# Router logits with the weights stationary in four column groups, then summed and turned by a second matmul

## The chip, the cores and the metric

One core of a Trainium2 chip runs the whole kernel. The metric is the device time of one execution in microseconds (us). A profile is one execution taken by the hardware profiler; its times count from the start of its span.

## The reference

Three layers follow one another; N = 2304 tokens, D = 512.

```python
# attention: q, k, v (4, 8, 576, 64), scores below the row's maximum - tau are dropped
scores = scale * np.matmul(q, k.transpose(0, 1, 3, 2))
...
x = np.ascontiguousarray(attn_out.transpose(0, 2, 1, 3)).reshape(B * S, H * D)
# router of the mixture of 8 experts
logits = x @ w_gate
noise_scale = np.log1p(np.exp(x @ w_noise))
noisy_logits = logits + noise_scale * noise
top2 = np.argpartition(-noisy_logits, 2, axis=1)[:, :2]
...
# each token goes through two experts, relu(x @ w1[e]) @ w2[e], mixed by a softmax of the two logits
# then a dense layer
h = x @ w_in
g = np.where(h > 0.0, h, alpha * (np.exp(np.minimum(h, 0.0)) - 1.0))
return (g @ w_out).astype(np.float32)
```

The change is in `x @ w_gate` and `x @ w_noise`: 2304 rows of 512 against 16 columns (8 experts, gate and noise side by side), in F32.

## The kernel before

The program is written engine by engine, with semaphores between them; the order of each engine's instructions is the order of the code.

**Attention.** Four batches of 40 tiles (8 heads, 5 tiles of 128 rows, the last of a head with 64). TILES is 40, NT is 5. For tile t TensorE's loop in `batch` does, in this order: `scores(t + 2)` (L1009 and L1010: two matmuls of 288 columns for each half, into the tile's two of six PSUM banks), `times_v(t - 2)` (L1033 and L1034: V stationary, 64 columns, going alternately to the upper and the lower 64 partitions of bank 7, O_BANK), and `transpose(t)` (L1018 and L1020: the masked exponentials turned into bank 6 and the middle of bank 7). VectorE's loop does `stats(t + 1)` (L738, L749) and `mask(t)` (L757). ScalarE's does `exp(t + 1)` (L500) and `evict(t)`: it waits for the transposes and for times_v, copies the ot part of bank 7, then pt from bank 6 (both through the helper at L475). `times_v` of the next tile waits for the ot copy, the next transposes for the pt copy. `fold` (L987, `back`) adds the two halves and turns them back to rows; VectorE normalizes them into x_rows (L778).

**The router beside it.** While batch b is in its attention, the router of batch b - 1 runs in the unused columns of the score banks (`beside(t)`, inside `scores(t)`, by `router_beside`). At t = 7 to 16 (X_AT = 7) TensorE transposes x_rows, two blocks of 128 columns a tile (L979); ScalarE copies them to xr_t (L475, named xr_t), which has two buffers. At t = 11, 13, 15, 17, 19 (GATE_AT = X_AT + 4) `gate` makes the 16 logits of 128 rows: four F32 matmuls accumulate in PSUM, the turned x block stationary (128 columns), the weights moving (16 columns). Since `scores(t)` is called two tiles ahead, the first gate stands in the stretch of TensorE's tile 9.

```python
for k in range(KC):
    mm = pe.matmul(g, xr_t[:, j % 2, k, :], wg[:, k, :], start=(k == 0), stop=(k == KC - 1))
```

VectorE copies them to g_sb (L742). From ROUTE_AT = G_DONE - 1 = 18 on, one `router_step` of VectorE follows the mask of each tile, 13 steps: softplus of the noise, both maxima, the mixing weights, and with `ranks` (L961, at RANK_AT = 29) each token's place in its expert's region. ScalarE's `router_logs` and `router_gap` stand behind `evict` at ROUTE_AT and ROUTE_AT + 8, and change the activation table. GpSimd waits for the indices (idx_ready) after head 7's split and scatters x_rows; between scatters it loads the next head and splits q and k into high and low parts (L389, L391).

**The end of the attention.** The last batch's router has nothing beside it: for j = 0 to 4 TensorE transposes x_rows (L1071), ScalarE copies 128x512 (L541), `gate` makes 16 logits in bank 2, VectorE copies all 80 columns (L804), then all steps follow, the scatter, and the first load of the mixture's blocks.

**After it.** 43 blocks of 128 rows go through the experts (L1093 to L1114), then the dense layer runs in 6 groups (L1153 to L1171).

## Time and profile before

| | us |
|---|---|
| median of 3 runs | 1453.25 |
| lowest, highest of them | 1445.9, 1454.02 |
| the profiled execution | 1453.69 |
| its span | 1452.1 |
| attention with the router beside it | up to about 424 |
| the last router's chain | 424 to 462 |
| experts | 462 to 1010 |
| dense layer | 1010 to the end |

The mean granted clock of TensorE is 0.973 of full. PE is TensorE's matmuls, PEld its weight loads, DVE is VectorE, ACT ScalarE, POOL GpSimd. An F32 matmul of the code is recorded as two passes, each with a weight load; F32R ones and transposes as one. In a timeline a run of equal instructions is one row, from the first's start to the last's end, with their count; a row like `128*64 128x128` is 128 rows by 64 columns of stationary data and a moving side of 128 columns. What stands in brackets is how long the engine was idle before, and what released it.

### The profile page before, as it was taken

To read this page: it belongs to the slowest core of one execution; us is meant where nothing else is said; L and a number is where in the kernel's file an instruction comes from. 1 tells how busy PE (TensorE), PEld (TensorE's weight loads), DVE (VectorE), ACT (ScalarE), POOL (GpSimd) and SP (SyncE) were. 2 spreads that over 40 slices of the span, in tenths; PEclk is the share of its full clock that TensorE was granted. 3 is DMA by queue.
4 is the path that set the end of the run, shared out by engine and by line. 5 is a ranking of instruction groups with operands and counts; after the bars stand their busy time and mean duration, and the time that the engine had idled before them with its cause. 6 is when DMAs were issued, how large, how long until landed. Compare 5 with 4: busy or idle time off the path is not lost.

```text
span 1452.1 us, 25559 instructions
## 1 busy us (share of the span) xinstructions
PE 1359.0 (94%) x8296; PEld 1155.0 (80%) x8297; DVE 610.8 (42%) x1471; ACT 538.2 (37%) x1026; POOL 417.8 (29%) x368
## 2 busy tenths in 40 slices
PE   6999999989982999999999999997699999999999
PEld 5878778778771788888888888885589999999898
DVE  6877777876844111111111111111663434343432
ACT  4666666656650222222222222221123232222232
POOL 5442363363322505052341514410531010101000
PEclk9999999999995999999999999999799999999999
DMA  5444355454324526445374645621621010101000
GB/s 173 146 130 144 99 172 149 115 172 133 115 70 139 181 80 238 159 159 184 127 239 148 202 157 158 218 100 45 219 62 65 0 65 0 65 0 65 0 22 22
DMA packets 67531, 171.88 MB, mean 118 GB/s; under 512 B 9232, under 2 KB 13456, under 8 KB 67472
## 3 DMA queue, kind: packets, MB, share of 16 engines
q0 software_dynamic: 25792, 79.70, 17.2%
q1 hardware_dynamic: 27856, 66.23, 14.6%
q10 hardware_dynamic: 13824, 25.17, 5.3%
q8 instruction: 36, 0.59, 0.2%
q14 instruction: 23, 0.19, 0.0%
HBM read 143.51 MB, written 27.53 MB: 118 GB/s over the span
## 4 chain that ended last, share of the span: by engine, by line
PE 88%; DVE 6%; issue 2%; ACT 2%; DMA 1%; ACTq 1%; POOL 1%; DVEq 0%; POOLq 0%
PE ps L1018 6%; PE ps L1093 6%; PE ps L1095 6%; PE ps L1104 6%; PE ps L1106 6%; PE ps L1094 6%; PE ps L1105 5%; PE ps L1033 5%; PE ps L1153 5%; PE ps L1171 4%; PE ps L1154 4%; PE ps L1155 4%; PE ps L1169 4%; PE ps L1170 4%; PE ps L1009 3%; PE ps L1114 2%
## 5 line engine op out<-in xcount | busy, mean ns | idle before, releaser
L361 POOL TENSOR_TENSOR w_lo<-w_raw,w_hi 128x1024 fp32r<-128x1024 f32 x80 | 191.3, 2398 | 176.8 <-DMA w_hi<-chunks 115.1
L875 DVE TENSOR_TENSOR ht_lo<-ps,ht_hi 128x512 fp32r<-128x512 f32 x86 | 55.4, 686 | 259.7 <-ACT ht_hi L475 259.7
L738 DVE TENSOR_REDUCE row_max<-ps 128x1 f32<-128x576 f32 x160 | 120.6, 754 | 86.6 <-PE ps L1010 84.3
L1093 PE MATMUL ps<-w_hi,xb_hi 128*128 x344 | 141.0, 410 | 2.5 <-DVE xb_lo L869 2.5
L500 ACT ACTIVATE e_sb<-ps,stat,exp_scale 128x576 f32<-128x576 f32 x160 | 134.0, 837 | 22.7 <-DVE stat L749 22.6
L1104 PE MATMUL ps<-w_hi,ht_hi 128*128 x344 | 140.0, 407 | 2.5 <-DVE ht_lo L875 2.5
L1095 PE MATMUL ps<-w_hi,xb_lo 128*128 x344 | 137.4, 399 | 0.0
L1153 PE MATMUL ps<-xt_hi,w_hi 128*128 (+1 forms) x384 | 132.9, 346 | 4.4 <-DVE g_raw L919 2.7
L1106 PE MATMUL ps<-w_hi,ht_lo 128*128 x344 | 136.6, 397 | 0.0
L1094 PE MATMUL ps<-w_lo,xb_hi 128*128 x344 | 136.5, 397 | 0.0
L1105 PE MATMUL ps<-w_lo,ht_hi 128*128 x344 | 135.5, 394 | 0.0
L1154 PE MATMUL ps<-xt_lo,w_hi 128*128 (+1 forms) x384 | 130.5, 340 | 0.0
L757 DVE SCALAR_TENSOR_TENSOR p_sb<-ps,stat,e_sb 128x576 f32<-128x576 f32 x160 | 129.6, 810 | 1.7 <-ACT e_sb L500 0.6
L1155 PE MATMUL ps<-xt_hi,w_lo 128*128 (+1 forms) x384 | 129.9, 338 | 0.0
L1009 PE MATMUL ps<-k_hi,q_pair 128*128 128x288 f32 x320 | 106.0, 347 | 12.2 <-POOL q_pair L391 12.2
L1018 PE MATMUL ps<-ident,p_sb 128*128 128x128 f32 x640 | 108.3, 293 | 9.6 <-DVE p_sb L757 9.1
L869 DVE TENSOR_TENSOR xb_lo<-ps,xb_hi 128x512 fp32r<-128x512 f32 x44 | 30.4, 692 | 204.7 <-ACT xb_hi L475 204.7
L1169 PE MATMUL ps<-w_hi,g_hi 128*128 128x512 f32 x288 | 114.1, 396 | 2.4 <-DVE g_lo L925 2.4
L1171 PE MATMUL ps<-w_hi,g_lo 128*128 128x512 f32 x288 | 114.3, 397 | 0.0
L1170 PE MATMUL ps<-w_lo,g_hi 128*128 128x512 f32 x288 | 113.1, 393 | 0.0
L1033 PE MATMUL ps<-pt,v_sb 128*64 128x128 f32 (+1 forms) x1280 | 100.2, 278 | 12.1 <-ACT ot L475 12.1
L475 ACT ACTIVATE ot<-ps 128x256 f32<-128x256 f32 (+1 forms) x162 | 61.7, 381 | 129.2 <-PE ps L1020 128.4
(177 smaller groups left out, 2542.7 us busy)
## 6 DMA issues: line engine op xcount, KB each, us to landing
w_raw<-chunks SPq DMA_DIRECT2D x80, 512.0 KB, 3.5
w_hi<-chunks POOLq DMA_DIRECT2D x16, 2048.0 KB, 12.3
xb<-x_routed ACTq DMA_DIRECT2D x45, 256.0 KB, 3.2
y_routed<-y_sb ACTq DMA_DIRECT2D x43, 256.0 KB, 2.4
k_raw<-k SPq DMA_DIRECT2D x32, 288.0 KB, 3.1
q_pair<-q POOLq DMA_DIRECT2D x32, 288.0 KB, 3.7
k_hi<-k POOLq DMA_DIRECT2D x32, 288.0 KB, 4.6
w_hi<-chunks POOLq DMA_DIRECT2D x16, 512.0 KB, 6.3
```

Of the source, the lines that this page charges most:

```text
L361: nc.gpsimd.tensor_tensor(w_lo[:, col], w_raw[:, s, :], w_hi[:, col].bitcast(F32), ALU.subtract).then_inc(sm["chunk_lo"], 1)
L1018: pe.transpose(ps[:, T_BANK, k * P:(k + 1) * P], p_sb[:, t % 2, k * P:(k + 1) * P], ident[:, :])
L1033: pe.matmul(halves[a], v_sb[:, h % 2, k, :], pt[:, t % 2, k, 0:r], start=(k % 2 == 0), stop=(k == 3))
L1093: pe.matmul(ps[:, 1 + n, :], xb_hi[:, k, :], w_hi[:, at], start=(k == 0), stop=False)
L1094: pe.matmul(ps[:, 1 + n, :], xb_hi[:, k, :], w_lo[:, at], start=False, stop=False)
L1095: mm = pe.matmul(ps[:, 1 + n, :], xb_lo[:, k, :], w_hi[:, at], start=False, stop=(k == KC - 1))
L1104: pe.matmul(ps[:, 5, :], ht_hi[:, k, :], w_hi[:, at], start=(k == 0), stop=False)
L1105: pe.matmul(ps[:, 5, :], ht_hi[:, k, :], w_lo[:, at], start=False, stop=False)
L1106: mm = pe.matmul(ps[:, 5, :], ht_lo[:, k, :], w_hi[:, at], start=False, stop=(k == FC - 1))
L1153: pe.matmul(bank, w_hi[:, w], xt_hi[:, at], start=(k == 0), stop=False)
L1154: pe.matmul(bank, w_hi[:, w], xt_lo[:, at], start=False, stop=False)
L1155: mm = pe.matmul(bank, w_lo[:, w], xt_hi[:, at], start=False, stop=(k == KC - 1))
```

## The change

The roles in the gate's matmuls are swapped. Each of the four blocks of weights is stationary, padded by zeros from 16 to 32 columns (GP = 32), and the turned x block moves, 128 columns. Each of the four writes its own 32 partitions of a 128x128 place, without accumulating: `gate_parts`, at times_v's tiles 9, 11, 13, 15, 17 (PART_AT = X_AT + 2), between `times_v` and `transpose`, into columns 256 to 383 of bank 7. In those tiles ScalarE's `evict` copies the place to gate_t before its ot copy. The new `gate` is one matmul with gate_t stationary and gate_sum moving: gate_sum (128x16, built once by VectorE from the identity) adds the four groups and so turns the result to rows. It stands where `gate` stood, two tiles later: GATE_AT is 13, G_DONE 21, RANK_AT 31, ROUTE_AT 20. At the end of the attention the parts go to banks 4 and 5, each copied by ScalarE behind the xr_t copy of the next block. xr_t's buffer is freed by the parts. The host adds the zeros to the weights (32 KB more).

```diff
--- before.py
+++ after.py
@@ -84,7 +84,8 @@
         ident = sb("ident", [P, P], F32)
         before = sb("before", [P, P], BF16)
         ones = sb("ones", [P, P], BF16)
-        wg = sb("wg", [P, KC, 2 * NE], F32)
+        GP = P // KC
+        wg = sb("wg", [P, KC, GP], F32)
         noise_sb = sb("noise_sb", [P, NB, NT, NE], F32)
         prefer = sb("prefer", [P, NT, NE], F32)
         valid = sb("valid", [P, NT, NE], F32)
@@ -123,6 +124,8 @@
         pt = sb("pt", [P, 2, KB, P], F32, a)
         ot = sb("ot", [P, NT + 2, P], F32, a)
         fold = sb("fold", [P, DH], F32, a)
+        gate_t = sb("gate_t", [P, NT, P], F32, a)
+        gate_sum = sb("gate_sum", [P, 2 * NE], F32, a)
         e_sb = sb("e_sb", [P, 2, S], F32, a)
         p_sb = sb("p_sb", [P, 2, NT * P], F32, a)
         x_rows = [sb(f"x_rows{i}", [P, NT, D], F32, a) for i in range(2)]
@@ -229,14 +232,15 @@
 
 
         X_AT = 7
-        GATE_AT = X_AT + 4
+        PART_AT = X_AT + 2
+        GATE_AT = PART_AT + 4
         G_DONE = GATE_AT + 2 * (NT - 1)
         RANK_AT = G_DONE + 10
         ROUTE_AT = G_DONE - 1
 
         names = """carried const0 consts ld_const tau_ld chain exp_less_1
             raw_loaded split_done qk_done max_done inverted stat_done exp_done mask_done pt_done ev_done pv_done o_done
-            xt_tp xt_ev gate_done g_copied z_neg z_exp z_ln gap_ready gap_exp taken_done rank_done rank_read
+            xt_tp xt_ev part_done gate_ev gate_done g_copied z_neg z_exp z_ln gap_ready gap_exp taken_done rank_done rank_read
             idx_ready scattered pad_ready padded tab_done
             chunk_lo x_loaded xt_done xhi_done xlo_done s1_done relu_done ht_done hhi_done hlo_done
             s2_done y_ev y_stored ot_last
@@ -494,7 +498,7 @@
                     if route and 0 <= i < 2 * NT:
                         if i % 2 == 0 and i >= 4:
 
-                            act.wait_ge(sm["gate_done"], CREDIT + (b - 1) * NT + i // 2 - 1)
+                            act.wait_ge(sm["part_done"], CREDIT + (b - 1) * NT + i // 2 - 1)
                         copy(xr_t[:, (i // 2) % 2, 2 * (i % 2):2 * (i % 2) + 2, :], beside(t)[:, :, 0:P], "xt_ev")
                     act.wait_ge(sm["mask_done"], CREDIT + b * TILES + max(t - 1, 0))
                     nc.scalar.activation(e_sb[:, t % 2, :].rearrange("p (a n) -> p a n", a=2), score(t), ACT.Exp,
@@ -507,6 +511,9 @@
                     act.wait_ge(sm["pt_done"], CREDIT + b * TILES + t + 1)
                     if t > 1 or route:
                         act.wait_ge(sm["pv_done"], CREDIT + b * TILES + t - 1)
+                    if route and PART_AT <= t <= PART_AT + 2 * (NT - 1) and (t - PART_AT) % 2 == 0:
+                        act.wait_ge(sm["part_done"], CREDIT + (b - 1) * NT + (t - PART_AT) // 2 + 1)
+                        copy(gate_t[:, (t - PART_AT) // 2, :], ps[:, O_BANK, 2 * P:3 * P], "gate_ev")
                     if t > 1 or route:
                         both = slice(sums_of(t - 2), tail_of(t) + 1, tail_of(t) - sums_of(t - 2))
                         copy(ot[:, both, :], ps[:, O_BANK, 0:2 * P].rearrange("p (a r) -> p a r", a=2), "ev_done")
@@ -537,9 +544,12 @@
             for j in range(NT):
                 act.wait_ge(sm["xt_tp"], CREDIT + j + 1)
                 if j >= 2:
-                    act.wait_ge(sm["gate_done"], CREDIT + (NB - 1) * NT + j - 1)
+                    act.wait_ge(sm["part_done"], CREDIT + (NB - 1) * NT + j - 1)
                 nc.scalar.activation(xr_t[:, j % 2, :, :], ps[:, j % 2, :].rearrange("p (k r) -> p k r", k=KC),
                                      ACT.Copy).then_inc(sm["xt_ev"], 2)
+                for i in [j - 1, j] if j == NT - 1 else [j - 1] if j else []:
+                    act.wait_ge(sm["part_done"], CREDIT + (NB - 1) * NT + i + 1)
+                    copy(gate_t[:, i, :], ps[:, 4 + i % 2, 0:P], "gate_ev")
             router_logs(NB - 1)
             router_gap(NB - 1)
 
@@ -666,6 +676,12 @@
             dve.wait_ge(sm["consts"], CREDIT + 11 + NE)
             link(nc.vector.tensor_copy(offs[:, :], region[:, :]))
             nc.vector.tensor_tensor(fold[:, :], ident[:, 0:DH], ident[:, DH:P], ALU.add).then_inc(sm["zero_x"], 1)
+            link(nc.vector.tensor_copy(gate_sum[:, :], ident[:, 0:2 * NE]))
+            for k in range(1, KC):
+                add = nc.vector.tensor_tensor(gate_sum[:, :], gate_sum[:, :], ident[:, k * GP:k * GP + 2 * NE], ALU.add)
+                if k < KC - 1:
+                    link(add)
+            add.then_inc(sm["zero_x"], 1)
 
             STEPS, RANK_STEP = 13, 10
 
@@ -950,7 +966,7 @@
             for s in credited:
                 pe.sem_inc(s, CREDIT)
             pe.wait_ge(sm["consts"], CREDIT + 11 + NE)
-            pe.wait_ge(sm["zero_x"], CREDIT + 11)
+            pe.wait_ge(sm["zero_x"], CREDIT + 12)
             pe.wait_ge(sm["ld_const"], CREDIT + 32)
             def ranks(place, r):
 
@@ -961,12 +977,16 @@
                     mm = pe.matmul(place, (before if shift == 0 else ones)[:, :], tk, start=(shift == 0), stop=(shift == NT))
                 return mm
 
-            def gate(g, r, j):
+            def gate_parts(place, r, j):
 
                 pe.wait_ge(sm["xt_ev"], CREDIT + 2 * (r * NT + j + 1))
                 for k in range(KC):
-                    mm = pe.matmul(g, xr_t[:, j % 2, k, :], wg[:, k, :], start=(k == 0), stop=(k == KC - 1))
-                return mm.then_inc(sm["gate_done"], 1)
+                    mm = pe.matmul(place[k * GP:(k + 1) * GP, :], wg[:, k, :], xr_t[:, j % 2, k, :], start=True, stop=True)
+                mm.then_inc(sm["part_done"], 1)
+
+            def gate(g, r, j):
+                pe.wait_ge(sm["gate_ev"], CREDIT + r * NT + j + 1)
+                return pe.matmul(g, gate_t[:, j, :], gate_sum[:, :], start=True, stop=True).then_inc(sm["gate_done"], 1)
 
             def batch(b, route, more):
                 def router_beside(t):
@@ -1043,6 +1063,8 @@
                         scores(t + 2)
                     if t > 1 or route:
                         times_v(t - 2)
+                    if route and PART_AT <= t <= PART_AT + 2 * (NT - 1) and (t - PART_AT) % 2 == 0:
+                        gate_parts(ps[:, O_BANK, 2 * P:3 * P], b - 1, (t - PART_AT) // 2)
                     transpose(t)
                     if ahead and used_by(t + 2) == t:
                         scores(t + 2)
@@ -1070,8 +1092,12 @@
                     for k in range(KC):
                         tr = pe.transpose(ps[:, j % 2, k * P:(k + 1) * P], x_rows[(NB - 1) % 2][:, j, k * P:(k + 1) * P], ident[:, :])
                     tr.then_inc(sm["xt_tp"], 1)
+                if j > 2:
+                    gate(ps[:, 2, (j - 3) * 2 * NE:(j - 2) * 2 * NE], NB - 1, j - 3)
                 if j > 0:
-                    gate(ps[:, 2, (j - 1) * 2 * NE:j * 2 * NE], NB - 1, j - 1)
+                    gate_parts(ps[:, 4 + (j - 1) % 2, 0:P], NB - 1, j - 1)
+            for j in range(NT - 2, NT):
+                gate(ps[:, 2, j * 2 * NE:(j + 1) * 2 * NE], NB - 1, j)
             ranks(ps[:, 3, 0:(NT + 1) * NE], NB - 1).then_inc(sm["rank_done"], 1)
 
 
@@ -1214,7 +1240,7 @@
     v2 = np.ascontiguousarray(tiled(np.asarray(v).reshape(BH, S, DH), DH).transpose(0, 2, 1, 3)).reshape(BH, P, NT * DH)
     noise = np.ascontiguousarray(tiled(np.asarray(moe_noise).reshape(B, S, E), E).transpose(2, 0, 1, 3))
     gate = np.concatenate([moe_w_gate, moe_w_noise], axis=1).reshape(KC, P, 2 * E)
-    gate = np.ascontiguousarray(gate.transpose(1, 0, 2))
+    gate = np.ascontiguousarray(np.concatenate([gate.transpose(1, 0, 2), np.zeros((P, KC, P // KC - 2 * E), np.float32)], axis=2))
 
     def first_chunks(w):
         return w.reshape(KC, P, F)
```

On TensorE, tile 9 of batch 1 and the tiles around it. In the rows of before, xr_t with wg is a gate:

```order
L1033 MATMUL ps<-pt,v_sb 64x128 x4
L1034 MATMUL ps<-ot,v_sb 64x128
L1018 MATMUL ps<-ident,p_sb 128x128 x4
L1020 MATMUL ps<-ident,p_sb 128x128
L979 MATMUL ps<-ident,x_rows 128x128 x2
L968 MATMUL ps<-wg,xr_t 128x16 x4
L1009 MATMUL ps<-k_hi,q_pair 128x288
```

The same place now, from the scores of tile 11 on; L984 are the parts, L1053 and L1054 times_v:

```order
L999 MATMUL ps<-ident,x_rows 128x128 x2
L1029 MATMUL ps<-k_hi,q_pair 128x288
L1030 MATMUL ps<-k_lo,q_pair 128x288
L1029 MATMUL ps<-k_hi,q_pair 128x288
L1030 MATMUL ps<-k_lo,q_pair 128x288
L1053 MATMUL ps<-pt,v_sb 64x128 x4
L1054 MATMUL ps<-ot,v_sb 64x128
L984 MATMUL ps<-xr_t,wg 32x128 x4
L1038 MATMUL ps<-ident,p_sb 128x128 x4
```

The four matmuls have left the stretch ahead of the scores and stand, with 32 columns stationary, between times_v and the transposes; one later matmul (L989, gate_sum and gate_t, 128x16) comes ahead of the scores two tiles on.

On ScalarE, the same tile of batch 1, now; L479 is the copying helper, L504 the exp:

```order
L479 ACTIVATE xr_t<-ps 128x256
L504 ACTIVATE e_sb<-ps,stat,exp_scale 128x576
L515 ISA
L479 ACTIVATE gate_t<-ps 128x128
L479 ACTIVATE ot<-ps 128x2x128
L479 ACTIVATE pt<-ps 128x4x64
```

The gate_t copy is new, five times in each of batches 1 to 3; the ot and pt copies behind it are as they were.

On TensorE at the end of the attention, before:

```order
L1071 MATMUL ps<-ident,x_rows 128x128 x8
L968 MATMUL ps<-wg,xr_t 128x16 x4
L1071 MATMUL ps<-ident,x_rows 128x128 x4
L968 MATMUL ps<-wg,xr_t 128x16 x4
L1071 MATMUL ps<-ident,x_rows 128x128 x4
L968 MATMUL ps<-wg,xr_t 128x16 x4
L1071 MATMUL ps<-ident,x_rows 128x128 x4
L968 MATMUL ps<-wg,xr_t 128x16 x8
```

and now, from the third block's transposes on:

```order
L1093 MATMUL ps<-ident,x_rows 128x128 x4
L989 MATMUL ps<-gate_sum,gate_t 128x16
L984 MATMUL ps<-xr_t,wg 32x128 x4
L1093 MATMUL ps<-ident,x_rows 128x128 x4
L989 MATMUL ps<-gate_sum,gate_t 128x16
L984 MATMUL ps<-xr_t,wg 32x128 x4
L989 MATMUL ps<-gate_sum,gate_t 128x16
L984 MATMUL ps<-xr_t,wg 32x128 x4
L989 MATMUL ps<-gate_sum,gate_t 128x16 x2
```

A gate's four matmuls have become four parts and, two blocks later, one matmul; the last two of these stand alone behind the last parts.

## Rows read from the trace of the kernel before

**Rows 1.** The page's first part: engine busy us (share of the span) xinstructions.

```profile
PE 1359.0 (94%) x8296; PEld 1155.0 (80%) x8297; DVE 610.8 (42%) x1471; ACT 538.2 (37%) x1026; POOL 417.8 (29%) x368
```

**Rows 2.** Four windows: length, busy PE, PEld, DVE, ACT, POOL; granted clock, DMA share, GB/s.

```profile
126.00:157.00 31.00, 31.00 (x295) 27.03 (x292) 20.85 (x63) 19.59 (x42) 11.66 (x11) 1.00 0.42 125
157.00:184.00 27.00, 23.90 (x203) 20.14 (x202) 22.41 (x70) 17.04 (x33) 7.30 (x9) 0.87 0.38 109
424.00:462.00 38.00, 9.36 (x76) 8.68 (x76) 16.22 (x70) 6.12 (x10) 9.73 (x10) 0.62 0.36 125
431.50:434.30 2.80, 2.66 (x19) 2.52 (x17) 0.03 (x1) 0.60 (x1) 0.00 (x0) 0.73 0.00 0
```

**Rows 3.** Groups by form: the gates' matmuls (xcount | busy us, mean ns | idle before).

```profile
L968 PE MATMUL ps<-wg,xr_t 128*128 128x16 f32 x160 | 20.0, 258 | 0.3 <-ACT xr_t L541 0.3
```

**Rows 4.** Timeline of TensorE, starts of three tiles' transposes in batch 1 (start us, us).

```profile
126.58 0.66 PE L1018 MATMUL ps<-ident,p_sb 128*128 128x128 f32 x4
...
129.72 0.66 PE L1018 MATMUL ps<-ident,p_sb 128*128 128x128 f32 x4
...
131.96 0.33 PE L1018 MATMUL ps<-ident,p_sb 128*128 128x128 f32 x1
```

**Rows 5.** Timeline of TensorE, L1033's starts in narrow windows; the last row is its weight side.

```profile
131.16 0.33 PE L1033 MATMUL ps<-pt,v_sb 128*64 128x128 f32 x2
...
131.32 0.50 PE L1033 MATMUL ps<-pt,v_sb 128*64 128x128 f32 x6
...
131.54 0.28 PE L1033 MATMUL ps<-pt,v_sb 128*64 128x128 f32 x2
131.65 0.38 PE L1034 MATMUL ps<-ot,v_sb 128*64 128x128 f32 x2
...
131.96 0.31 PEld L1018 LDWEIGHTS ps<-ident,p_sb 128*128 128x128 f32 x3 [0.17 <-issue]
```

**Rows 6.** Waits from 126 to 157 us (engine line waited for: us, times, longest us).

```profile
POOL k_lo L389 <- DMA k_hi<-k: 12.7, 3, 5.6
ACT ot L475 <- PE ps L1020: 11.4, 11, 1.8
```

**Rows 7.** Timeline of ScalarE in batch 1, and one 128x128 copy after the last tile.

```profile
130.52 0.38 ACT L475 ACTIVATE ot<-ps 128x256 f32<-128x256 f32 x1 [1.27 <-PE ps L1020]
...
423.65 0.28 ACT L475 ACTIVATE ot<-ps 128x128 f32<-128x128 f32 x1 [0.19 <-PE ps L1034]
```

**Rows 8.** Timeline of batch 1's router steps: table loads, and VectorE beside GpSimd.

```profile
156.38 1.28 ACT L482 ACT_TABLE_LOAD   x1
157.94 0.88 DVE L686 SCALAR_TENSOR_TENSOR r<-g_sb,r 128x40 f32<-128x40 f32 x1 [1.89 <-ACT r L482]
158.85 0.20 DVE L688 TENSOR_TENSOR r<-r,noise_sb 128x40 f32<-128x40 f32 x1
...
174.69 1.40 POOL L391 TENSOR_TENSOR q_pair<-q_raw,q_pair 64x576 fp32r<-64x576 f32 x1
175.04 1.10 DVE L703 TENSOR_TENSOR pick<-r,c 128x40 f32<-128x40 f32 x1
...
186.27 1.00 DVE L727 CAST idx_now<-idx_f 128x10 uint32<-128x10 f32 x1
```

**Rows 9.** Timeline of the chain after the last attention tile.

```profile
426.24 1.09 PE L1071 MATMUL ps<-ident,x_rows 128*128 128x128 f32 x8 [0.84 <-DVE x_rows L778]
431.60 2.57 PE L968 MATMUL ps<-wg,xr_t 128*128 128x16 f32 x16
431.85 0.60 ACT L541 ACTIVATE xr_t<-ps 128x512 f32<-128x512 f32 x1 [0.69 <-PE ps L1071]
434.27 0.24 DVE L804 COPY g_sb<-ps 128x80 f32<-128x80 f32 x1 [8.08 <-PE ps L968]
```

**Rows 10.** The start: VectorE's fold, and TensorE's first matmul.

```profile
L668 DVE TENSOR_TENSOR fold<-ident x1: 224/224/224, 5.2 to 5.2; 128x64 f32<-128x64 f32 x1
...
12.16 0.58 PE L1009 MATMUL ps<-k_hi,q_pair 128*128 128x288 f32 x1 [12.16 <-POOL q_pair L391]
```


## The prediction

> **What bounds the kernel now.** First the page's busy table [rows 1]: TensorE has a matmul in flight for 94% of the span, VectorE 42%, ScalarE 37%. Then the windows [rows 2]: from 126 to 157 us, where the router's logits of one batch are made beside the attention of the next, TensorE is busy for all of 31.00 us. From 157 to 184 us it is busy for 23.9 of 27 us: here VectorE does the router's small steps and ScalarE changes tables. From 424 to 462 us, after the last attention tile, it is busy for 9.4 of 38 us: a chain through TensorE, ScalarE and VectorE with nothing beside it. Then the groups by form [rows 3]: the logits' matmuls, L968, are 160 passes (20 tiles, 4 multiplies each, every F32 multiply recorded as two passes), 20.0 us of busy time. That is all that can be removed, 1.4% of the span. Last the timeline of TensorE over two attention tiles [rows 4] and at single starts [rows 5], which gives the prices.
>
> The change touches two places: 15 gates inside batches 1 to 3, where TensorE sets the pace, and 5 gates in the chain after 424 us. The MoE blocks and the dense part after 462 us keep every instruction.
>
> **A gate as it is.** In rows 4, a tile's transposes begin at 126.58, the next at 129.72, the next at 131.96. The first stretch has a gate, the second has none, and the rest is alike: 3.14 - 2.24 = 0.90 us for one gate, 8 passes at 0.11 us. Its moving side is only 16 columns, so what is paid is the load of 128 stationary columns.
>
> **The parts.** Four multiplies with 32 stationary and 128 moving columns, 8 passes, each multiply in a column group of its own. No row has four groups. The nearest is L1033, four multiplies of 64 stationary and 128 moving columns that go alternately to two groups [rows 5]: two of its eight passes have started by 131.20, six start from 131.32 on, two from 131.54 on, and L1034 follows at 131.65. So they start in pairs, one of each group: 0.16 us to the second pair and 0.11 us for each further one ((131.65 - 131.32) / 3). A pass that streams 128 columns costs 0.11 us however many stationary columns it has, and a pass in the other group is free. Taken to four groups, the first passes of all four start together and the second passes 0.16 us later.
> Changing the width costs as well. L1034's two passes start at 131.65 and about 131.76, and the transposes of full width at 131.96: 0.20 us after a start, of which rows 5 show 0.17 as "issue" (and 0.16 ahead of L1033). The parts stand between L1034 and the transposes, so the change back to full width is there already, and one change, from 64 to 32 columns, is new. No row has it; I take the same 0.20 (bounds: 0.11, a plain next start, and 0.20).
> Sum for the parts: 0.20 to the first start, 0.16 to the second, 0.02 for starts that aren't quite together = 0.38 us. Bounds: 0.29 if the narrowing costs nothing; 0.60 if only two groups run side by side (two more steps of 0.11); 1.02 if none do (six more).
>
> **The later multiply.** gate_t stationary (128 columns), gate_sum moving (16 columns): the same shape as one of L968's four, two passes, 2 x 0.11 = 0.22 us.
>
> **Together in the attention.** 0.38 + 0.22 = 0.60 against 0.90: 0.30 saved for each gate, 15 x 0.30 = 4.5 us. TensorE is the bound there by rows 2, and VectorE and ScalarE wait for it in that stretch: ScalarE waits 11.4 us for its transposes there [rows 6], and VectorE is busy for 20.9 of 31 us [rows 2], so a shorter TensorE tile is a shorter tile.
>
> **ScalarE's new copy.** Each part is copied, 128x128, ahead of the ot and pt copies of the same tile; the nearest row of that shape is 0.28 us [rows 7]. Queued behind it are the ot copy, for which times_v of the next tile waits, the pt copy, for which the next transposes wait, and the next exp. In a tile without other router work the ot copy runs 130.52 to 130.90 [rows 7] and times_v starts at 131.16 [rows 5]. With 0.28 in front the copy ends at 131.18: up to 0.1 us late with the signal. This is the tightest place, and only two of five part tiles in a batch are followed by so short a tile (the others have a fold matmul too). I take 0.3 us in all; with no cover at any of the 15 it would be 15 x 0.28 = 4.2 us; at best it costs nothing. The pt copy is next used by the transposes at 131.96 [rows 4]. The wait for the parts itself costs nothing: ScalarE waits there for the transposes, which stand behind the parts.
>
> **The router's steps move.** G_DONE goes up by two, so the router's 13 steps run in tiles 20 to 32 in place of 18 to 30. The stall by ScalarE's table loads (1.28 us each, [rows 8]) stays and is moved by two tiles. Three of the steps now lengthen while GpSimd splits a head [rows 8]: L686 0.88 us against 0.20 for its like, L703 1.10 and L727 1.00; with 0.20 as what they cost alone, 2.4 us of VectorE a batch. GpSimd's splits stay where they are, and other steps (5, 9 and 10) come under them, small operations of the same kinds. I cost this at nothing, with bounds of one such operation (1 us) either way in each of three batches: -3 to +3 us. The scatters on GpSimd's queue ask for the indices two tiles (5 us) later and push back the issue of the next head's loads; GpSimd spends 12.7 us in this stretch waiting for just such loads [rows 6], but TensorE never waits for a split outside the start, so a few us of it are cover.
>
> **The chain at the end.** Before, transposes and gates take 426.24 to 434.27 [rows 9]; the last two gates, 16 passes, take 2.57 us, at a granted clock that falls to 0.73 of full in that window, so part of it at 1.2 GHz: 0.16 us a pass. After: the last parts wait for the last xr_t copy (431.85 + 0.60 before, at the earliest a little sooner now), then 0.3 to 0.4 us of parts, a signal, a 0.28 us copy and two later multiplies of 0.22 to 0.32 us each, one of them beside the copy. Old from that xr_t start: 434.27 - 431.85 = 2.4. New: 0.6 + 0.4 + 0.1 + 0.28 + 0.1 + 0.3 = 1.8, and the tiles ahead of it are a bit shorter. I take 1.0 us (bounds 0 and 1.6). All that follows hangs on it.
>
> **At the start** four small VectorE operations and 32 KB more of weights are added: the fold is made at 5.2 us, TensorE starts at 12.16 us behind GpSimd's split [rows 10]. They fit in those 7 us.
>
> **Sum.** 4.5 - 0.3 + 1.0 = 5.2 us. The profiled execution took 1453.7 us (span 1452.1), so 1448.5; it lies 0.4 us above the median of the three runs, which themselves spread over 8 us. A measurement of this kernel can tell about 1% (14.5 us) from no change, and this isn't that.
>
> **Rivals.**
> *Only two groups at a time.* L1033 shows two groups side by side, nothing shows four. With two at a time a gate costs 0.60 + 0.22 = 0.82: 15 x 0.08 = 1.2 us saved, with 0.3 lost and about 0.6 won at the end: 1452.2.
> *Passes start in the order of the code.* Both passes of one multiply would then come before the next group's first, a second pass waits for its own first, and the eight passes start in five steps: 1, 2, 2, 2, 1. The parts would cost 0.20 + 0.16 + 3 x 0.11 = 0.69 and a gate 0.91: nothing saved in the attention, -0.3 for the copy, +0.6 at the end, 1453.4. Rows 5 speak against it: L1033 starts in pairs from the first on, where the order of the code would leave the first pass alone.
> The Trainium skill ("TensorE: Matmul & The Clock Gate", Part 3: Packing small matmuls) has this order as a rule: matmuls are strictly first in, first out, in start and in end. By the pairs of rows 5 the trace doesn't follow it for F32 passes in two groups.
> *Slower: the column groups exclude each other.* Eight starts in a row: 1.02 + 0.22 = 1.24, 0.34 more than now, 15 x 0.34 = 5.1 us, about 0.3 for the copy and nothing won at the end: 1459.1. It decides as soon as the parts cost over 0.68 us. For it speaks that no row has 32-column groups; against it that two groups do start in pairs [rows 5].
> *Router steps fall worse (or better).* The bounds above: 1445.5 to 1451.5 on top of the forecast, and up to 1455 with the copy uncovered.
>
> **How the numbers follow.** Four groups side by side, as forecast: 0.65, own range 1443 to 1453. Two at a time, 1452.2: 0.14. In the order of the code, 1453.4: 0.06. Excluding groups, 1459: 0.05. Steps or copy worse than bounded, 1453 to 1456: 0.10. The bounds of the forecast's costs (narrowing +1.4, copy +0.3 / -3.9, steps +3 / -3, end +0.6 / -1.0) and the spread of the runs (8 us over three) give 1441.5 to 1455.5. Faster by over 1% would need 14.5 of the 20 us that L968 has: 0.03. Slower by over 1% needs more than the slowest rival: 0.02. Within 1%: 0.95.
>
> **What would show it.** The parts' first four passes start within 0.03 us, the others 0.16 later, and the next transposes 0.2 after that; the first of a batch's stretches with parts (3.14 us in rows 4) has no later multiply yet and takes 2.24 + 0.38 = 2.62 us; "issue" idle appears ahead of the parts; times_v behind a copied part starts without waiting for ot; g_sb's last copy comes some 5 us earlier (near 429); the 462 to 1452 us part keeps its length. I am wrong if the four starts are 0.11 apart, if TensorE waits for ot in the tiles after a part, or if the stall around tiles 20 to 32 grows by more than 1 us a batch.

## The result, and the profile after

The changed kernel takes 1440.8 us (median of 4 runs, 1440.0 to 1443.7); the kernel before took 1452.0 in the same session (4 runs, 1445.9 to 1454.0). The ratio is 0.9927, with a 95% interval of 0.9899 to 0.9954: 10.6 us less, where 5.2 were forecast. It is 0.7 us below the wide range of 1441.5 to 1455.5, and 2.2 below the forecast's own of 1443 to 1453. (A ratio compares a kernel with runs of before in the same session and is not exactly the quotient of the two medians, which lie 11.2 us apart.) The profiled execution took 1440.29 us (span 1438.7), 13.4 us less than that of before.

The page's busy line of the changed kernel, against [rows 1]:

```profile
PE 1348.9 (94%) x8336; PEld 1140.8 (79%) x8337; DVE 609.4 (42%) x1475; ACT 541.2 (38%) x1046; POOL 419.6 (29%) x368
```

TensorE has 40 more instructions (20 later multiplies of two passes) and 10.1 us less busy time. Its groups by form, with the two that take the place of [rows 3]:

```profile
L984 PE MATMUL ps<-xr_t,wg 128*32 128x128 f32 x160 | 8.5, 285 | 0.3 <-ACT xr_t L548 0.3
L989 PE MATMUL ps<-gate_sum,gate_t 128*128 128x16 f32 x40 | 6.2, 230 | 0.1
```

160 passes of 285 ns each, but only 8.5 us busy: busy time counts overlapping passes once, so more than one runs at a time. 14.7 us in place of 20.0. Five of those gates stand in the end chain, so this group alone cannot give the 10 us.

TensorE's timeline in batch 1 of the changed kernel, in two tiles and in one narrow window, against [rows 4, 5] (x8 are the eight passes of one gate's parts; the rows behind the "..." are part of the stall spoken of below):

```profile
128.38 0.66 PE L1038 MATMUL ps<-ident,p_sb 128*128 128x128 f32 x4
...
130.41 0.27 PE L1054 MATMUL ps<-ot,v_sb 128*64 128x128 f32 x1
130.61 0.32 PE L984 MATMUL ps<-xr_t,wg 128*32 128x128 f32 x4
...
130.61 0.43 PE L984 MATMUL ps<-xr_t,wg 128*32 128x128 f32 x8
130.97 0.66 PE L1038 MATMUL ps<-ident,p_sb 128*128 128x128 f32 x4
...
133.28 0.44 PE L1038 MATMUL ps<-ident,p_sb 128*128 128x128 f32 x2
...
164.86 0.66 PE L1053 MATMUL ps<-pt,v_sb 128*64 128x128 f32 x8 [2.00 <-ACT ot L479]
165.32 0.51 PE L1054 MATMUL ps<-ot,v_sb 128*64 128x128 f32 x2
165.76 1.11 PE L1038 MATMUL ps<-ident,p_sb 128*128 128x128 f32 x4
```

L1054's last pass starts at 130.41 and the parts at 130.61: 0.20 us for the change of width. A window that ends at 130.63 holds three starts of L984, one that ends at 130.70 holds four, and so does one that ends at 130.74; one that ends at 130.77 holds all eight. So four passes start together, and the other four 0.13 to 0.16 us later. The first four must belong to four groups, since in one group the starts are 0.11 us apart (see *one_group* below). The transposes follow 0.36 us behind the first part. The tile takes 130.97 - 128.38 = 2.59 us, in place of 3.14 with an old gate, and the next one, which has a copy of gate_t in front of its ot copy, 2.31 in place of 2.24.

ScalarE, VectorE and GpSimd in the timeline of the same kernel, against [rows 7, 8]:

```profile
131.87 0.28 ACT L479 ACTIVATE gate_t<-ps 128x128 f32<-128x128 f32 x1 [0.83 <-PE ps L1040]
132.05 0.38 ACT L479 ACTIVATE ot<-ps 128x256 f32<-128x256 f32 x1
...
160.77 1.28 ACT L486 ACT_TABLE_LOAD   x1
...
162.32 1.28 ACT L504 ACT_TABLE_LOAD   x1
162.33 0.20 DVE L702 SCALAR_TENSOR_TENSOR r<-g_sb,r 128x40 f32<-128x40 f32 x1 [2.04 <-ACT r L486]
162.57 0.20 DVE L704 TENSOR_TENSOR r<-r,noise_sb 128x40 f32<-128x40 f32 x1
```

L702 takes 0.20 us where its like took 0.88 beside GpSimd's split, so the steps did come out from under a split. The two table loads still hold ScalarE, and TensorE waits 2.00 us for its ot copy; behind that wait the same four transposes take 1.11 us in place of 0.66, the time of TensorE's lower level.

The end chain of the changed kernel in the timeline, against [rows 9]:

```profile
415.91 1.09 PE L1093 MATMUL ps<-ident,x_rows 128*128 128x128 f32 x8 [0.84 <-DVE x_rows L794]
...
421.44 0.86 PE L989 MATMUL ps<-gate_sum,gate_t 128*128 128x16 f32 x4
421.57 0.28 ACT L479 ACTIVATE gate_t<-ps 128x128 f32<-128x128 f32 x1 [0.38 <-PE ps L984]
422.40 0.24 DVE L820 COPY g_sb<-ps 128x80 f32<-128x80 f32 x1 [6.55 <-PE ps L989]
```

From the first transposes to g_sb's copy it takes 422.40 - 415.91 = 6.49 us, before 434.27 - 426.24 = 8.03. Windows of the changed kernel with the granted clock, against [rows 2]: the attention with gates and without, the whole end chain, and what follows.

```profile
126.00:157.00 31.00, 31.00 (x315) 25.54 (x313) 22.57 (x66) 21.64 (x49) 12.23 (x12) 1.00 0.47 140
157.00:184.00 27.00, 25.00 (x210) 20.78 (x212) 21.46 (x68) 17.78 (x36) 7.20 (x10) 0.87 0.37 109
...
411.20:422.40 11.20, 8.95 (x105) 6.72 (x103) 0.74 (x4) 5.15 (x14) 0.00 (x0) 1.00 0.01 2
```

**Where 13.4 us went.** The starts of each tile's transposes give the stages. Tiles 0 to 18, with all the gates, take 49.2 us in each batch before, and 1.47, 1.47 and 1.59 less after: -4.5 in all (all up to batch 1 takes 1.8 more, before the first gate). The rest of the attention is -7.6, all in tiles 19 to 36, where TensorE waits: summed over what such a tile takes undisturbed (2.04 to 2.48 us), the stalls are 15.8 us and were 22.9. From the last tile to g_sb's copy (the end chain below) it is 11.20 against 12.73: -1.5. The MoE and dense parts hold their length within 1.6 us. So the gates gave what was forecast, and the question is whether the other 9 us belong to the change.

### The profile page after: what moved, and what is told of

The parts are those of the page before. It is cut to its first block, busy times and chain, and to the rows that moved or that the text cites. A ratio compares the mean times of both kernels' runs of the same rounds, so it can differ in the third digit from the quotient of the medians.

```text
span 1438.7 us, 25681 instructions
## 1 busy us (share of the span) xinstructions
PE 1348.9 (94%) x8336; PEld 1140.8 (79%) x8337; DVE 609.4 (42%) x1475; ACT 541.2 (38%) x1046; POOL 419.6 (29%) x368
## 3 DMA queue, kind: packets, MB, share of 16 engines
q0 software_dynamic: 25792, 79.70, 17.2%
## 4 chain that ended last, share of the span: by engine, by line
PE 87%; DVE 4%; DMA 3%; issue 2%; POOL 2%; ACT 1%; ACTq 1%; POOLq 0%; DVEq 0%; SPq 0%
PE ps L1038 6%; PE ps L1119 6%; PE ps L1121 6%; PE ps L1130 6%; PE ps L1132 6%; PE ps L1120 6%; PE ps L1131 6%; PE ps L1053 5%; PE ps L1197 4%; PE ps L1195 4%; PE ps L1179 4%; PE ps L1196 4%; PE ps L1180 4%; PE ps L1181 4%; PE ps L1029 3%; PE ps L1030 2%
## 5 line engine op out<-in xcount | busy, mean ns | idle before, releaser
L504 ACT ACTIVATE e_sb<-ps,stat,exp_scale 128x576 f32<-128x576 f32 x160 | 134.1, 838 | 22.3 <-DVE stat L765 22.1
L1029 PE MATMUL ps<-k_hi,q_pair 128*128 128x288 f32 x320 | 105.9, 346 | 13.3 <-POOL q_pair L395 13.3
L575 ACT ACTIVATE h_sb<-ps 128x512 f32<-128x512 f32 x86 | 51.4, 597 | 156.2 <-PE ps L1121 156.2
L1053 PE MATMUL ps<-pt,v_sb 128*64 128x128 f32 (+1 forms) x1280 | 99.7, 277 | 10.6 <-ACT ot L479 10.6
```

## Is it the change: the same kernels again, and the steps' move alone

*before_again* and *after_again* change nothing. *steps_late2* is the kernel before with the router's steps in the changed kernel's tiles, *steps_late1* moves them by one, and *after_steps_late1* does so in the changed kernel.

```
 steps_late2 (before)                    steps_late1 (before)
-        RANK_AT = G_DONE + 10          -        RANK_AT = G_DONE + 10
-        ROUTE_AT = G_DONE - 1          -        ROUTE_AT = G_DONE - 1
+        RANK_AT = G_DONE + 12          +        RANK_AT = G_DONE + 11
+        ROUTE_AT = G_DONE + 1          +        ROUTE_AT = G_DONE
```

> The kernel before, with only the router's steps moved by two tiles (ranks at tile 31, steps from tile 20), gates as they were. Theory: of the 11 us that were gained about 5 come from where these steps fall, since the stalls that they cause (table loads, steps beside GpSimd's splits) cost more where they push TensorE to 1.2 GHz; expected about 0.9965 of the kernel before (5 us less) and fewer stretches at half clock between 112 and 424 us than in the profile of before. Rival A: the place of the steps is worth nothing and the gates with the end chain gave all of it; expected 1.000. Rival B: the faster gates and the steps only work together; expected 1.000 here too, but with stalls in other tiles.

> The kernel before, with the router's steps moved by one tile (ranks at 30, steps from 19). If the place in the cycle of five tiles decides, as the theory has it, this lands between the kernel before and the one moved by two, or off that line by up to 4 us either way: 1446 to 1453. If it is the lateness itself that helps, it is half of the gain of two tiles, about 2.5 us. If the place is worth nothing: 1.000.

> The changed kernel, with the router's steps one tile later still (ranks at 32, steps from 21). Theory: gates and end chain stay as they are (tiles with parts 2.59 us, 6.5 us from the last fold to g_sb), and only the stalls from tile 21 on change: between 3 us faster and 5 us slower than the changed kernel, 0.990 to 0.996 of the kernel before. Rival A (the gates gave all): the same as the changed kernel, 0.9927.

> The kernel before, unchanged, for a second profile. The first had about 20 us at half clock between 112 and 424 us. If the stretches at half clock come from chance of when the stalls fall, this profile has another sum of them, and the time follows it by about half a microsecond for each; if they belong to the code, the same tiles (20, 21, 30 to 32) are slow again. Ratio 1.000.

| run | median us (n) | ratio to before, 95% |
|---|---|---|
| steps_late2 | 1451.4 (12) | 1.0002 (0.9979 to 1.0026) |
| steps_late1 | 1454.7 (12) | 1.0018 (0.9999 to 1.0036) |
| after_steps_late1 | 1443.9 (12) | 0.9949 (0.9932 to 0.9967) |
| before_again | 1450.0 (12) | 1.0008 (0.9982 to 1.0033) |
| after_again | 1443.6 (9) | 0.9934 (0.9911 to 0.9958) |

> The changed kernel, unchanged, for more runs and a second profile. The theory is now: gates inside batches 1 to 3 give 4.6 us (1.6, 1.5 and 1.5, the same in every profile), the end chain gives 1.5 us where TensorE keeps its full clock and up to 5 us where the kernel before runs it at 1.2 GHz, some 2.8 us on average (12.7, 16.1, 14.2 and 13.0 us with the old chain in four profiles, 11.2 and 11.2 with the new), and the router's steps give nothing on average. Sum 7.4 us, ratio 0.995. Rival: the first measurement (0.9927) is the true size, and something gives 3 us more in every run.

The gain repeats. Over all sessions before has a median of 1452.6 us (137 runs, from 1443 to 1463), after of 1443.3 (13 runs): 9.4 us. The move of the steps by two tiles gives nothing that can be measured (a move by one is if anything 2 to 3 us slower in both kernels, at the edge of what can be told), so the forecast's "nothing" for it stands, although the profile after shows 7 us of stalls less. That difference belongs to the single executions: the stalls were 22.9 us in the first profile of before and 16.4 in before_again's, 16.5 in steps_late2's and 24.0 in steps_late1's. One profile of each kernel can't tell 7 us of stalls.

## The two halves of the change

*parts_inside_only* is the changed kernel with old, accumulating gates in the end chain. *parts_at_end_only* has them inside the attention, with the router's steps in their old tiles, and parts in the end chain alone.

```
 parts_inside_only (against after; the end chain)
-                    gate_parts(ps[:, 4 + (j - 1) % 2, 0:P], NB - 1, j - 1)
+                    gate_whole(ps[:, 2, (j - 1) * 2 * NE:j * 2 * NE], NB - 1, j - 1)
-            for j in range(NT - 2, NT):
-                gate(ps[:, 2, j * 2 * NE:(j + 1) * 2 * NE], NB - 1, j)
```

> Parts and later multiply inside batches 1 to 3 (and the router's steps two tiles later), but at the end of the attention the old gates of four accumulating multiplies. Theory: 4.6 us of the 7.4 stay, ratio 0.9968; tiles as in the changed kernel (2.59 us for the first with parts), end chain from the last transposes to g_sb 12.7 to 16 us as in the kernel before. Rival (the end gives only the 1 us of the prediction): 0.996 and a chain below 12.5 us.

> Old gates inside batches 1 to 3 and the router's steps where they were; the parts only in the end chain. Theory: 2.8 us (1.5 to 4.9), ratio 0.998, last transposes to g_sb 11.2 us. Rival (the end gives 1 us or less): 0.9993 or above.

Inside alone: 1448.4 us (12 runs), 0.9967 (0.9951 to 0.9984), 4.8 us. At the end alone: 1450.2 (12 runs), 0.9977 (0.9952 to 1.0001), 3.3 us, at the edge of what can be told. Together 8.1 of the 9.4. The first half has the forecast's size (4.2 with the copy), the second is three times its 1.0.

Why the end is worth more is in the windows of other executions, each from the last tile's transposes to g_sb's copy (first number the length, the one ahead of the last two the granted clock). Old gates, in before_again, in parts_inside_only and in before_one_table (a kernel told of below):

```profile
415.08:431.15 16.07, 13.89 (x95) 12.99 (x93) 0.74 (x5) 4.09 (x9) 0.00 (x0) 0.73 0.00 0
415.08:422.40 7.32, 5.25 (x54) 4.46 (x53) 0.74 (x4) 2.30 (x6) 0.00 (x0) 1.00 0.00 0
```

```profile
411.56:428.73 17.17, 15.13 (x95) 14.09 (x93) 0.74 (x4) 4.18 (x9) 0.00 (x0) 0.66 0.00 1
```

```profile
410.43:428.07 17.64, 15.76 (x95) 14.81 (x93) 0.74 (x5) 4.20 (x9) 0.00 (x0) 0.63 0.00 0
```

New gates, in after_again:

```profile
412.95:425.23 12.28, 10.34 (x105) 7.49 (x103) 0.74 (x5) 5.29 (x14) 0.00 (x0) 0.86 0.01 2
```

The same 95 instructions take from 12.7 to 17.6 us, and the lower the granted clock of the window, the longer it is. TensorE waits here for ScalarE and VectorE more than once, and with old gates it falls to 1.2 GHz somewhere in the chain: in before_again at 422.4 us, behind the chain's first gate (its second row: full clock up to there, so the remaining 8.75 us ran at half). With old gates seven profiles with the whole computation give 12.7, 12.7, 13.0, 14.2, 16.1, 17.2 and 17.6 us (mean 14.8). With parts in four groups seven give 11.2 four times, 12.3, 12.3 and 12.4 (mean 11.7). That is 3.1 us, and only 1.5 of it was to be seen in the two first profiles, the one of before at a clock of 0.94. Two things make it more. Old gates are almost all weight loads on TensorE (9.6 us of weight side in 12.7; the new ones have 6.7 in 11.2), and at half the clock one takes nearly twice as long: in before_again the first gate's eight loads take 0.97 us, the second's 1.83. And the clock does not come back with the old gates. In all seven of their profiles it falls within the chain and is still at half at g_sb's copy. With parts in four groups it is full up to the copy in four profiles; in the other three it falls about 5 us into the chain and is full again ahead of the copy, as in three windows of after_again:

```profile
412.95:417.80 4.85, 3.09 (x36) 2.53 (x35) 0.74 (x4) 1.21 (x4) 0.00 (x0) 1.00 0.00 0
418.00:421.00 3.00, 3.00 (x23) 1.96 (x25) 0.00 (x0) 1.45 (x4) 0.00 (x0) 0.51 0.00 0
422.00:425.23 3.23, 3.05 (x39) 2.18 (x38) 0.00 (x1) 1.81 (x5) 0.00 (x0) 1.00 0.01 3
```

That is what the profiles have in common; why the clock comes back with the one form and not with the other was not tried by itself.

## Four groups, or one

*one_group* puts all four parts into the first column group, so nothing can overlap. Each part overwrites the one before it: three of the four blocks are left out of the logits, and the routing is another. The stretch behind the routing is no longer for it (1016.8 us from g_sb's copy to the end, 1016.3 in after).

```
-   mm = pe.matmul(place[k * GP:(k + 1) * GP, :], wg[:, k, :], xr_t[:, j % 2, k, :], start=True, stop=True)
+   mm = pe.matmul(place[0:GP, :], wg[:, k, :], xr_t[:, j % 2, k, :], start=True, stop=True)
```

> The changed kernel with all four parts written to the first column group (each overwrites the one before, and the other groups' partitions hold what was there; so three of four blocks are left out of the logits). Same widths, same count. Theory: eight passes then start one behind another at 0.11 us, 1.02 us for the parts in place of 0.36: a tile with the first parts takes 3.2 to 3.3 us in place of 2.59, 15 x 0.66 = 10 us and about 3 us in the end chain, 13 us slower than the changed kernel. Rival: 32-column passes are cheap by themselves, whatever their group: 2.6 us for the tile and the time of the changed kernel.

1455.8 us (10 runs), ratio 1.0028 (1.0013 to 1.0043): slower than before by 4.1 us, and 12.5 above after. TensorE's timeline in its batch 1:

```profile
126.17 0.66 PE L1039 MATMUL ps<-ident,p_sb 128*128 128x128 f32 x4
...
128.40 1.06 PE L985 MATMUL ps<-xr_t,wg 128*32 128x128 f32 x8
129.39 0.66 PE L1039 MATMUL ps<-ident,p_sb 128*128 128x128 f32 x4
```

The eight passes now take 0.99 us to the transposes behind them ((0.99 - 0.20) / 7 = 0.11 us from start to start), where four groups take 0.36, and the tile 3.22 in place of 2.59: +0.63, against the 0.64 that the rival "the groups exclude each other" was priced at (1.02 - 0.38). The end chain takes 14.34 us at full clock, in place of 11.20. Together, 15 x 0.63 + 3.1 = 12.6 us, this accounts for the 12.5. This is the whole worth of the column groups: without them the form that the change picks loses.

## The stall at the logarithm: order of work on ScalarE

*evict_first* puts the eviction of the tile after ROUTE_AT ahead of the next tile's exponential, so that TensorE's ot isn't behind the second table load.

```
-                    if t + 1 < TILES or more:
+                    if (t + 1 < TILES or more) and not (route and t == ROUTE_AT + 1):
                         exp(t + 1)
                     evict(t)
+                    if route and t == ROUTE_AT + 1:
+                        exp(t + 1)
```

> The changed kernel, with ScalarE's copies of tile 21 ahead of the exp of tile 22, so ahead of the load of the exp table: TensorE no longer waits 2.0 us for the ot copy in tile 22. Theory: the wait is shortened but not gone, as the exp of tile 22 comes 0.6 us later and the mask and transposes of tile 22 wait for it; excess of tiles 22 and 23 together down from 2 to 4.5 us to 1 to 2.5, where it pushes TensorE less often to 1.2 GHz; 1 to 5 us less than the changed kernel in all. Rival: the wait only changes its name (from the ot copy to p_sb) and the time is that of the changed kernel.

1449.1 us (12 runs), 0.9975 (0.9956 to 0.9994): 5.8 us slower than after. The wait has another name in its timeline and is longer:

```profile
165.40 1.12 PE L1040 MATMUL ps<-ident,p_sb 128*128 128x128 f32 x4 [2.46 <-DVE p_sb L775]
```

2.46 us for p_sb, which waits for the exponential behind the load, in place of 2.00 for ot; the passes behind it are at half the clock again. The tile with the wait takes 5.0 us in each batch (4.5 to 4.7 in after), and the one behind it 4.40 each time, where after has 4.40, 2.48 and 3.69. Neither the theory (1 to 5 us less than after) nor the rival (the time of after) came out. Which operation stands behind the loads can be chosen, that one does cannot.

## Without the logarithm: what the place of the steps is worth

Four kernels leave out the logarithm (a copy in its place), and with it the table loads; the router's values, and so its routing, are then others.

```
-                nc.scalar.activation(r0[:, :, :], r1[:, :, :], ACT.Ln, bias=1.0).then_inc(sm["z_ln"], 1)
+                nc.scalar.activation(r0[:, :, :], r1[:, :, :], ACT.Copy).then_inc(sm["z_ln"], 1)
```

> The kernel before without the router's logarithm (a copy stands in its place, so softplus is left out as exp), and so without the two table loads in each of batches 1 to 3. Theory: the time of every kernel here is a fixed part (1416.5 us of span for old gates inside) plus the excess of tiles 19 to 36 (16 to 24 us over the profiles of before) plus the end chain (12.7 to 17 us). Without table loads about 3 us a batch of excess go and the half clock behind them: 8 to 12 us less than the kernel before, ratio 0.992 to 0.9945, and a narrower spread of runs than 18 us. Rival: the wait moves to another place, ratio above 0.997.

> The changed kernel without the logarithm, as in before_no_ln. Theory: gates inside 4.6 us and the end chain (with less of the table loads there) 1.5 to 5 us faster than before_no_ln, 6 to 9 us in all. Rival (the changed kernel gains in the stalls of tiles 19 to 24 because its steps stand two tiles later): only 5 us or less faster than before_no_ln, since these stalls are gone from both.

> The kernel before, old gates, router's steps two tiles later, and the logarithm left out as in before_no_ln (no table loads). In before_no_ln step 1 falls beside GpSimd's splits in tile 19 in all three batches (its two operations take 1.98, 2.38 and 1.82 us in place of 0.40) and tile 20 stalls by 1.7 to 2.7 us; in after_no_ln it doesn't. Theory (the place of the steps decides here, not the new gates): tile 20's and 22's excess is below 0.3 us, excess of tiles 19 to 36 falls from 19.2 us to 8 to 13 us, and the time lies 5 to 8 us under before_no_ln, ratio 0.992 to 0.994. Rival (only together with shorter tiles): no change against before_no_ln, 0.9974.

> As after_no_ln, but with the old gates in the end chain. Theory: the end chain takes 13 to 17 us in place of 11 to 13.3, the rest is as in after_no_ln: 2 to 4 us more than after_no_ln, ratio 0.989. Rival (the end gives 1 us, as predicted): 0.9875 and below.

| without the logarithm | median us (n) | ratio to before, 95% |
|---|---|---|
| before_no_ln | 1449.1 (12) | 0.9974 (0.9956 to 0.9991) |
| late2_no_ln (steps two tiles later) | 1442.2 (10) | 0.9927 (0.9905 to 0.9950) |
| inside_no_ln (new gates inside only) | 1434.6 (6) | 0.9876 (0.9846 to 0.9905) |
| after_no_ln | 1434.1 (4) | 0.9868 (0.9849 to 0.9887) |

Now the same move of the steps, worth nothing with the loads, is worth 0.0047 or 7 us. And after gains 9 us from losing the loads, before only 3 to 4, where 8 to 12 were expected: so after_no_ln lies 15 us below before_no_ln, and not 6 to 9.

*inside_no_ln* speaks less clearly for the end chain. It was expected 2 to 4 us above after_no_ln and lies 0.5 above it, although its chain takes 16.1 us in its profile, at a clock of 0.73, against 13.3 in after_no_ln's. Its ratio and that of after_no_ln are 0.0008 apart, with intervals of 0.002 to 0.003 either way, so this pair neither confirms 3 us for the end chain nor rules them out.

## Keeping TensorE busy in the gaps

*busy_gaps* adds matmuls that nobody reads, a filler: before the last ranks, after them, and around the dense part's first transposes.

```
+            def keep_busy(n):
+                for _ in range(n):
+                    pe.matmul(ps[:, 6, :], w_hi[:, 0:P], w_hi[:, 0:512], start=True, stop=True)
```

> The changed kernel, with matmuls that nobody reads (512 columns from w_hi into bank 6) where TensorE stands idle: 18 ahead of the last ranks, 85 behind them, 36 ahead of the dense layer's first transposes and 9 behind each of its three. Theory: the granted clock then stays full where it was half in the changed kernel (425 to 459 us and 1002 to 1022 us), of which 8 us at the experts' start and 15 us at the dense layer's start had work: 3 to 4 us and 5 to 7 us less, some 8 to 10 us less than the changed kernel, ratio 0.987. Rival: the added matmuls come late or delay what they stand ahead of, and the gain is eaten: 0.993 or more.

1444.1 us (6 runs), 0.9938 (0.9922 to 0.9955): nothing against after. The mean granted clock rose from 0.977 to 0.989 of full, and the time didn't fall. Its profile has another reason for each place. Ahead of the experts TensorE is idle for 2.69 us between the filler's end and the first transposes, and the experts' first matmuls run at half clock as they do in after (0.63 us each, up to 460.1 us), so here the filler did not keep the clock. At the dense layer's start it did: the first matmuls take 0.34 us in place of 0.52, and the 25th of them starts 22.98 us behind the experts' last one, in place of 26.07. But these 3.1 us are lost again at the next transposes, which wait for ya. GpSimd fetches its rows behind its splits of the weights, and so these transposes start 56.3 us behind the experts' last matmul in both kernels. Row one is after, row two busy_gaps:

```profile
1054.22 0.66 PE L1162 MATMUL ps<-ident,ya 128*128 128x128 f32 x4 [1.70 <-DVE ya L915]
1055.41 1.11 PE L1169 MATMUL ps<-ident,ya 128*128 128x128 f32 x4 [6.57 <-DVE ya L915]
```

The longer wait also has half the clock behind it (1.11 us for 0.66).

## One table with both functions

The Trainium skill ("ScalarE: Activation LUTs", Table sets: the hidden batching unit, and Rules for kernel authors) says that one table set holds the exponential and the logarithm, and that a kernel with both should use it. The loads that the compiler places go from one set to another and back; one load by hand of that set, ahead of ScalarE's first instruction, replaces them, with the whole computation kept. Each load of the compiler's takes 1.28 us in the trace, two in each of batches 1 to 3 and two more behind the end chain.

```
+            def one_table():
+                act.add_instruction(mybir.InstLoadActFuncSet(act_func_set_id=6, name=nc.get_next_instruction_name(),
+                                                             engine=mybir.EngineType.Activation, ins=[], outs=[]))
+
+            one_table()
             batch(0, False, True)
```

> The changed kernel, whose only edit is that ScalarE loads one table set with both the exponential and the logarithm by hand ahead of its first instruction (the Trainium skill, "ScalarE: Activation LUTs", Table sets, names such a set), so that the whole computation stays and no load stands before or behind L486 or in the end chain. Theory (what the kernels without the logarithm gained came from the loads, 2 x 1.28 us per batch and two of 1.28 in the end chain): no ACT_TABLE_LOAD row in the attention, stall excess of tiles 19 to 36 about 9.4 us as in after_no_ln (16 to 18 with the loads), end chain about 2.6 us shorter from the last gate to g_sb's copies, 1434 to 1436 us, ratio 0.986 to 0.989. Rival A (the exponential of this set is slower than that of the set now loaded): L504's mean of 838 ns rises and the time is at or over 1443. Rival B (the gain of the kernels without the logarithm came from other data in the router, so other routing in the MoE part): the loads are gone, the attention is shorter by under 2 us, and the time is 1440 to 1443.

> The kernel before with the same single table load by hand, the whole computation kept. Theory (without the loads the place of the router's steps in tiles 18 to 30 costs 7 us, as steps 5 and on fall beside GpSimd's splits): 1447 to 1450, ratio 0.997 to 0.999, as before_no_ln had 1449.1; between before_one_table and after_one_table then 13 to 15 us, more than the 9 us of the change with the loads. Rival (the place is of no account and before_no_ln was high by chance): 1443 to 1445, as far below before as after_one_table is below after.

> The kernel before with one table load by hand and the router's steps two tiles later (RANK_AT = G_DONE + 12, ROUTE_AT = G_DONE + 1, the tiles in which the changed kernel has them), the gates unchanged, the whole computation kept. Theory (without the loads the place of the steps decides over 7 us): 1442 to 1444, ratio 0.992 to 0.994, against 1450.1 of before_one_table; the remaining 8 us to after_one_table (1434.2) are the gates and the end chain. Rival (the 7 us between before_no_ln and late2_no_ln came from other data in the router): 1448 or more, and the gates would carry 14 us.

| with one table | median us (n) | ratio to before, 95% |
|---|---|---|
| before_one_table | 1450.1 (12) | 0.9985 (0.9962 to 1.0008) |
| late2_one_table | 1440.7 (6) | 0.9926 (0.9901 to 0.9950) |
| after_one_table | 1434.2 (5) | 0.9868 (0.9843 to 0.9894) |

*after_one_table* beats both kernels: 9 us below after, 18 below before. ScalarE's group by form of after_one_table has the exponential at 838 ns, as after has it, so the rival of a slower exponential is out, and the only table load left is the one by hand at the start:

```profile
L504 ACT ACTIVATE e_sb<-ps,stat,exp_scale 128x576 f32<-128x576 f32 x160 | 134.1, 838 | 25.9 <-DVE stat L770 25.8
```

In its profile the window behind the gates of batch 1 runs at full clock, 0.87 in after:

```profile
157.00:184.00 27.00, 24.37 (x233) 20.13 (x231) 25.79 (x77) 17.22 (x36) 9.38 (x10) 1.00 0.38 110
```

The three kernels repeat the numbers of those without the logarithm within 1.5 us, so these weren't an effect of other routing. The steps' move is worth 0.0059 or 8.6 us, the gates and the end chain 0.0058 or 8.4, by the ratios; the medians alone, from different sessions, give 9.5 and 6.5. The two loads behind the end chain are no part of it: without them the ranks come 1.3 us sooner behind g_sb's copy (4.9 us for 6.2), but the experts' first transposes, which wait for a DMA, start 28.3 us behind it either way.

Why the place counts only now is in the timeline of before_one_table, steps in their old tiles:

```profile
155.40 1.41 POOL L389 TENSOR_TENSOR k_lo<-k_raw,k_hi 128x576 fp32r<-128x576 f32 x1 [3.00 <-DMA k_hi<-k]
...
156.29 0.58 DVE L691 SCALAR_TENSOR_TENSOR r<-g_sb,r 128x40 f32<-128x40 f32 x1 [0.61 <-ACT r L482]
156.77 1.40 POOL L391 TENSOR_TENSOR q_pair<-q_raw,q_pair 64x576 fp32r<-64x576 f32 x1
156.90 1.33 DVE L693 TENSOR_TENSOR r<-r,noise_sb 128x40 f32<-128x40 f32 x1
...
160.07 0.66 PE L1023 MATMUL ps<-ident,p_sb 128*128 128x128 f32 x4 [1.73 <-DVE p_sb L762]
```

Two operations of 0.20 us take 0.58 and 1.33 while GpSimd splits a head, VectorE's row_max comes late, and TensorE waits 1.73 us for p_sb. In late2_one_table the same two stand behind the split (the one ahead of them, L687, takes 0.95 us beside it, and no tile is longer for that):

```profile
157.30 1.41 POOL L391 TENSOR_TENSOR q_pair<-q_raw,q_pair 64x576 fp32r<-64x576 f32 x1
...
160.82 0.20 DVE L691 SCALAR_TENSOR_TENSOR r<-g_sb,r 128x40 f32<-128x40 f32 x1 [0.40 <-ACT r L482]
161.06 0.20 DVE L693 TENSOR_TENSOR r<-r,noise_sb 128x40 f32<-128x40 f32 x1
```

With the loads there, TensorE stalls for ScalarE in that tile in any case, and VectorE's late operations lie beside it: the tile takes 4.6 to 5.3 us in before and 4.5 to 5.2 two tiles later in steps_late2, but 3.8 to 4.1 in before_one_table and 2.5, undisturbed, in late2_one_table. The profiles of the two kernels account for 2.9 us in the attention (302.9 against 300.0 from batch 1's first transposes to the last tile's) and 4.9 in the end chain (17.64 at a clock of 0.63 against 12.71 at 0.94), in which they have the same instructions. In the pair without the logarithm it is 9.2 us in the attention (309.7 against 300.5) and 1.0 in the chain. How much of the 8.6 us comes through the end chain, where it hangs on when the clock falls, single profiles don't tell.

## Why the prediction was right or wrong

- *The parts.* Right: 0.36 us against 0.38, with 0.20 for the change of width; first tile 2.59 against 2.62. The four first passes start together. The rivals with two groups, with excluding groups, and with the order of the code are out. A 32-column pass in one group costs 0.11 us too, so the price by the pass was right. By the Trainium skill's first in, first out ("TensorE: Matmul & The Clock Gate", Part 3: Packing small matmuls) a group's second pass would start ahead of the next group's first, if the two passes of a multiply are neighbours in the queue. This trace doesn't agree, since four passes in four groups start ahead of 130.64 and the other four behind 130.74; which pass belongs to which multiply no row names.
- *Gates in the attention, 15 x 0.30.* Right: 4.5 us in the traces, and 4.8 (2.3 to 7.1, copy included) in parts_inside_only.
- *The copy, 0.3 us.* Right in kind: the first tile behind a copied part is 0.07, 0.05 and 0.00 us longer in the three batches, the third such tile 0.04, 0.04 and 0.00, so 0.2 us in all.
- *The steps' move, nothing.* The number is right as the kernel stands (1.0002, with 3 to 4 us either way), but by luck: the forecast's reason was that as many small operations would come under GpSimd's splits as before, and the runs show another, that the table loads cover the move. Once they are gone it is worth 7 to 9 us.
- *The end chain, 1.0 us (0 to 1.6).* Wrong, and the step that failed. It was worked out from one execution of before whose chain ran at a clock of 0.94. This chain varies by 5 us with the clock, and the old gates bear most of it: 3.1 us by fourteen profiles, 3.3 by parts_at_end_only (with an interval from -0.1 to 7.0). [Rows 2] had the fall to half the clock in this very chain; one bound of the term should have been the same chain with the fall as early as it can come.
- *The base.* The sum was made against 1453.7 us of one execution. The median over all sessions is 1452.6, 1.1 us lower.
- *The sum.* 9.4 us where 5.2 stood. The end chain gives 2.1 of the missing 4.2. The other 2 us stay open: the halves add up to 8.1 with intervals of 2.5 us and more, and 1 to 2 us may lie in stalls that single executions scatter by 7. The sign "g_sb's last copy near 429" came out at 422.4, but most of that is such a scatter of the stalls.
- *The range and the chances.* The range was to allow for the bounds of each term and for the spread of three runs. Simply added, the bounds give 1443.2 to 1456.4, so neither 1441.5 nor 1455.5 follows from them, and its low end took the end chain at its upper bound of 1.6. The chances named "within 1%" as the case, and the ratio, 0.9927, is that, with an interval that ends just beyond it at 0.9899.

## What to carry to other kernels

A small F32 multiply whose wide side is stationary pays for the load of 128 columns; with the narrow side stationary in column groups of its own, four such multiplies cost 0.36 us in place of 0.90, but only if they overlap: in one group the same form loses. Price a serial chain between stages at both clock levels, from more than one profile, since a change that shortens it can be worth more than its instructions at full clock. And before moving small operations about, look for a longer stall in the same tile: it makes the move look worthless until it is removed, here by one table load with both functions.
